# The attention bias of two heads made by VectorE in two instructions, not by GpSimd in one

### What does this kernel compute?

```python
rel = pos[:, None] - pos[None, :]
slopes = 2.0 ** (-8.0 * (np.arange(H, dtype=np.float32) + 1) / H)
bias = slopes[:, None, None] * (-np.abs(rel).astype(np.float32))[None, :, :]
mask = (rel >= 0) & (rel < 128)
scores = np.where(mask, scale * (q @ k.T) + bias[None], -1000000000.0)
attn = exp(scores - max); attn = attn / (attn.sum(-1) + 1e-9)
x = attn @ v                                       # 2304 tokens x 512
out = sum over e of p[:, e] * (relu(x @ w1[e]) @ w2[e])      # 4 experts of 512 x 1024 x 512
# then the slotted mixture: softmax over tokens, 8 small experts, softmax back
```

### Which lines change?

The one GpSimd instruction that multiplied the distances by two slopes, both operands broadcast, becomes two VectorE instructions, one for each head, with the slope as a per-partition scalar. In the lead the biases come one step later in the program, at the end of VectorE's step; in the expert loop they stay at piece 2, after `mask_min` and ahead of `inverse`.

```diff
         def bias_at(v):
-            n = (v + 9) // ATT
-            return n if (v + 9) % ATT == 0 and 0 < n <= KD else None
+            n = (v + 8) // ATT
+            return n if (v + 8) % ATT == 0 and 0 < n <= KD else None
 ...
-            def pair_bias(p, n, buf, freed):            # GpSimd
-                i = head(p, n)
-                pool.wait_ge(s_neg, FROM + freed)
-                pool.nop(nofuse=True)
-                pool.tensor_tensor(bias[buf][:, :, :],
-                                   relm[:, :].unsqueeze(1).broadcast_to([P, 2, BAND + WIN]),
-                                   slopes[:, bass.ds(2 * i, 2)].unsqueeze(2).broadcast_to([P, 2, BAND + WIN]),
-                                   ALU.mult).then_inc(s_bias, 1)
 ...
+            def pair_bias(p, n, buf, freed):            # VectorE
+                i = head(p, n)
+                dve.wait_ge(s_neg, FROM + freed)
+                dve.nop(nofuse=True)
+                for h in range(2):
+                    ins = dve.tensor_scalar(bias[buf][:, h, :], relm[:, :],
+                                            slopes[:, bass.ds(2 * i + h, 1)], None, ALU.mult)
+                ins.then_inc(s_bias, 1)
+
+            dve.wait_ge(s_const, 3 + H)
+            dve.wait_ge(s_rel, 4)
+            pair_bias(0, 0, 0, 0)
 ...
                         for s_ in body_steps(p, e, last, MASK_AT, t):
                             mask_min(*s_, False)
+                        if t == 2 and p + 1 < PASSES and (p + 2 < PASSES or not last):
+                            n = KD * (p + 1) + e + 1
+                            pair_bias(p + 2 if last else p + 1, n, 0, place(n, 0))
                         for s_ in body_steps(p, e, last, INV_AT, t):
                             inverse(*s_, False)
 ...
                 if 0 <= j < LEAD:
                     inverse(*step(j), True)
+                n = bias_at(v)
+                if n is not None:
+                    pair_bias(n // KD, n, n % 2, place(n - 1, 0))
```

More of the change, by code:

```diff
@@ L785, in x_rest @@
                                    xT_hi[:, :, n, :].bitcast(F32), ALU.subtract).then_inc(s_xlop, 1)
-            pool.wait_ge(s_const, 3 + H)
-            pool.wait_ge(s_rel, 4)
-            pair_bias(0, 0, 0, 0)
             for v in range(FIRST, LEAD):
-                n = bias_at(v)
-                if n is not None:
-                    pair_bias(n // KD, n, n % 2, place(n - 1, 0))
                 j = v + LEAD_N
@@ L820, in expert @@
                         if p + 1 < PASSES:
-                            n = KD * (p + 1) + e + 1
-                            if t == 2 and (p + 2 < PASSES or not last):
-                                pair_bias(p + 2 if last else p + 1, n, 0, place(n, 0))
                             if last and t == COMB_AT[0]:
```

### Where does the old version spend its time?

The page is one execution under the profiler, slowest core; times in us unless marked ns, Lnnn a source line. Parts: engine busy times, 40 slices in busy tenths (PEclk is TensorE's granted clock), DMA queues, the critical chain, the costliest instruction groups (busy, mean ns, idle before and its releaser), DMA issues.

```text
span 948.2 us, 18256 instructions
## 1 busy us (share of the span) xinstructions
PE 927.7 (98%) x5997; PEld 782.2 (82%) x5997; DVE 565.5 (60%) x1111; ACT 450.9 (48%) x1018; POOL 630.6 (67%) x566
## 2 busy tenths in 40 slices
PE   8999999999999999999999999999999999999994
PEld 5588888888888888888888888888888989897532
DVE  5876656655656775655655655865656565655702
ACT  5855455445545664544544544654444444433312
POOL 5988676676679796676676679886666667651000
PEclk9999999999999999999999999999999999999998
DMA  7722241241231331331231311213241314147896
GB/s 297 272 85 81 83 147 48 91 141 45 95 138 46 102 133 45 95 139 44 99 133 44 103 56 46 88 67 134 67 133 66 133 66 135 47 153 275 347 394 249
DMA packets 32659, 117.69 MB, mean 124 GB/s; under 512 B 3040, under 2 KB 3168, under 8 KB 32608
## 3 DMA queue, kind: packets, MB, share of 16 engines
q1 hardware_dynamic: 32608, 117.03, 34.4%
HBM read 112.30 MB, written 4.72 MB: 123 GB/s over the span
## 4 chain that ended last, share of the span: by engine, by line
PE 87%; POOL 3%; DMA 2%; DVE 2%; ACT 1%; issue 1%; SPq 0%; DVEq 0%; ACTq 0%; POOLq 0%
PE banks L1557 41%; PE banks L1538 35%; DMA slot_w<-m2w 2%; PE banks L1398 2%; PE banks L1448 1%; PE banks L1461 1%; PE banks L1428 1%; PE banks L1690 1%; PE banks L1502 1%; PE banks L1616 1%; PE banks L1425 1%; POOL h_lo L768 0%; PE banks L1671 0%; POOL pr L717 0%; POOL xT_lo L784 0%
## 5 line engine op out<-in xcount | busy, mean ns | idle before, releaser
L1207 DVE SCALAR_TENSOR_TENSOR acc<-banks,prob,acc 128x512 f32<-128x512 f32 x288 | 215.5, 748 | 201.9 <-PE banks L1557 201.4
L1557 PE MATMUL banks<-w_hi,h_hi 128*128 128x512 f32 x576 | 228.6, 397 | 0.3 <-POOL h_lo L768 0.3
L1557 PE MATMUL banks<-w_hi,h_lo 128*128 128x512 f32 x576 | 228.4, 397 | 0.0
L1557 PE MATMUL banks<-w_lo,h_hi 128*128 128x512 f32 x576 | 227.2, 394 | 0.0
L768 POOL TENSOR_TENSOR h_lo<-c,h_hi 128x384 fp32r<-128x384 f32 x141 | 152.5, 1097 | 106.2 <-ACT c L960 105.9
L748 POOL TENSOR_TENSOR ws_lo<-w_sum,ws_hi 128x1024 fp32r<-128x1024 f32 x47 | 113.5, 2415 | 66.4 <-ACT ws_hi L934 66.4
L958 ACT ACTIVATE h_hi<-c 128x384 fp32r<-128x384 f32 x141 | 73.3, 520 | 152.2 <-PE banks L1557 81.8
L1557 PEld LDWEIGHTS banks<-w_hi,h_lo 128*128 128x128 f32 x576 | 107.9, 187 | 23.4
L1538 PE MATMUL banks<-xT_lo,ws_hi 128*128 128x384 f32 x376 | 126.4, 336 | 0.0
L1538 PE MATMUL banks<-xT_hi,ws_lo 128*128 128x384 f32 x376 | 125.9, 335 | 0.0
L1538 PE MATMUL banks<-xT_hi,ws_hi 128*128 128x384 f32 x376 | 125.8, 335 | 0.0
(11 more groups left out here) (196 smaller groups left out, 1537.4 us busy)
## 6 DMA issues: line engine op xcount, KB each, us to landing
w_raw<-w SPq DMA_DIRECT2D x96, 512.0 KB, 3.7
slot_w<-m2w SPq DMA_DIRECT2D x4, 2048.0 KB, 11.8
early<-m2w SPq DMA_DIRECT2D x12, 512.0 KB, 5.4
early<-m2w SPq DMA_DIRECT2D x3, 2048.0 KB, 12.0
qk_a<-qk_t SPq DMA_DIRECT2D x10, 576.0 KB, 6.2
v_a<-v_n SPq DMA_DIRECT2D x10, 576.0 KB, 7.1
qk_b<-qk_t SPq DMA_DIRECT2D x10, 576.0 KB, 7.7
v_b<-v_n SPq DMA_DIRECT2D x10, 576.0 KB, 5.2
```

The costliest lines, as they stand in the source:

```text
L1207: dve.scalar_tensor_tensor(acc[:, tile, :], ps_y[tt % 2][:, :], prob[:, tile, bass.ds(e, 1)], acc[:, tile, :], ALU.mult, ALU.add).then_inc ...
L1557: ins = pe.matmul(ps_y[tt % 2][:, :], hh[:, f, tt * P:(tt + 1) * P], wp[u % 2][:, f, :], start=m == 0, stop=m == 3 * FT - 1)
```

### What were the times without the change?

| what | value |
|---|---|
| time, median of 3 runs | 949.41 us |
| time of the profiled execution, and its span | 950.01 us, 948.2 us |
| busy: TensorE, VectorE, ScalarE, GpSimd | 927.7, 565.5, 450.9, 630.6 us |
| TensorE busy in 0 to 18, 18 to 36, 36 to 58 us | 15.38, 17.21, 19.86 us |
| GpSimd busy in the same three stretches | 9.06, 14.35, 21.85 us |
| TensorE busy in 126 to 320 us | 194.00 us of 194.00 us |
| TensorE's waits for others in 75 to 830 us | 0.5 us in all |
| bias instructions on GpSimd | 12, of 1.252 to 1.965 us, from 4.2 to 492.0 us |

### What did the forecast say?

TensorE was taken to bound nearly all of the kernel, with only the lead, the first 58 us, able to move. 0.4 us won and about 0.1 us lost made 0.3 us faster: 949.1 us, between 948.2 and 950.5 us.

### Faster or slower?

The kernel needs nearly the same time, 0.32% more.

The changed kernel takes 952.97 us (median of 7 executions, 951.46 to 953.27) against 949.38 us before (7 executions, 949.01 to 949.98). The ratio is 1.0032 with a 95% interval of 1.0021 to 1.0044: the change makes the kernel slower, by about 3.6 us here and by 3.2 us in a second measurement (952.83 against 949.66 us).

The account below looks back on a forecast made before the run.

Parts of the forecast that it names:

- That the expert loop wins and loses nothing: Expert loop, seven of twelve biases: moving them buys and costs nothing, as TensorE is busy and GpSimd and VectorE have idle time.
- That VectorE's pair costs 0.9 us, of which the idle time of 0.48 us and later waits absorb all but 0.1 us: Lead: two 320-column instructions at 0.45 us each; the last pair slips some 0.4 us, mostly absorbed; about 0.1 us lost.
- the strongest way to the other side: Lead: instructions held beside busy GpSimd, three pairs about 2.2 us each, TensorE stalls perhaps 0.7 us each; about 951.3 us.
- That 0.3 to 0.5 us comes back because VectorE's subtraction of 1.63 us gets shorter once GpSimd's bias beside it is gone: Lead, GpSimd's 1.97 us bias at 36.75 us removed: VectorE's earlier reciprocal lets the next GpSimd instruction start 0.3 to 0.5 us sooner.
- That a short wait costs only itself: Lead, not stated in the prediction: waits were priced only as time, such as TensorE stalls of perhaps 0.7 us each.

### Why was the prediction wrong?

The forecast was no change, 949.1 us within 948.2 to 950.5 us; the measured time is 952.97 us. The main cause is two pairs of bias instructions in the lead, the fourth and the fifth: VectorE's instructions on them were held beside a busy GpSimd, 2.18 and 1.91 us a pair against 0.68 us with GpSimd idle. They cost the lead 1.7 us, and the same in each of three traces in which the clock stayed whole. With these two pairs alone put back on GpSimd the kernel took 949.41 us against 949.66 us before, and the loss was gone.

*That the expert loop wins and loses nothing* was right. With only the loop's biases on VectorE the kernel took 949.66 us against 949.95 us; six of the seven pairs there took 0.67 or 0.68 us. One was held beside GpSimd and took 1.85 us, but TensorE had work throughout and didn't wait for it.

*That VectorE's pair costs 0.9 us, of which the idle time of 0.48 us and later waits absorb all but 0.1 us* is the step that failed: it priced the pair by its columns and put the wait for GpSimd at nothing. The 0.9 us was too much for the instructions (0.68 us), and left out what they wait for. In the first profile of the changed kernel each of the four held instructions ends 0.18 or 0.19 us after the GpSimd instruction beside it, and GpSimd worked without a gap there, so one pair was held twice. The Trainium skill, page "SBUF — State Buffer", section "Who interferes with whom", says that VectorE and GpSimd share a pair of ports, that a `tensor_scalar` in its two-port mode and a VectorE instruction with two inputs in SBUF both contend with GpSimd (the latter only with a GpSimd instruction that reads SBUF), and that whoever comes later is blocked fully. The traces agree: the pair with one tensor operand went from 0.68 to 2.18 us, one with two operands from 1.01 to 2.51 us. Which mode the instruction ran in, no trace here shows. The rows before the change had the warning, an 18-column scalar instruction of 1.10 us beside a busy GpSimd. The prediction named it as the strongest way to the other side and priced it at 951.3 us, with three pairs held; two were (the third took 0.69 us), so the mechanism was seen and given too little weight. That a pair of 0.68 us, not held, would have been absorbed at these two places is not shown: no run has one there.

*That 0.3 to 0.5 us comes back because VectorE's subtraction of 1.63 us gets shorter once GpSimd's bias beside it is gone* was wrong as well: it took 1.51 us. The other GpSimd instruction beside it, the difference of tokens, set its end: it ended at 36.79 us before and 37.30 us after, the subtraction at 37.61 and 38.10 us, 0.82 and 0.80 us later. Where no GpSimd instruction ran beside it, in the second profile of the changed kernel, it took 0.95 us. By the same sign the 1.97 us bias had itself waited for VectorE: it ended 1.11 us after the subtraction, and takes 1.25 us with no one in its way. The row was read in the wrong direction.

*That a short wait costs only itself* was assumed silently. In the changed kernel TensorE waits 0.80 and 1.14 us within 5 us. In one trace its granted clock then stayed whole; in another it fell to 0.52 between 36 and 38 us. Executions with a mean clock of 0.994 were four of seven, and five of six when it was measured again. The kernel before has the first of the two waits too, and none of its 40 executions beside the experiments shows a clock under 0.996.

What each costs is read inside each trace, from VectorE's reciprocal ahead of the fourth pair to GpSimd's clearing of the accumulator at the end of the lead:

| kernel | reciprocal, us | clearing, us | between, us |
|---|---|---|---|
| before | 29.38 | 62.83 | 33.45 |
| whole lead back on GpSimd | 29.26 | 62.73 | 33.47 |
| fourth and fifth pair back on GpSimd | 29.02 | 62.48 | 33.46 |
| changed, first profile | 28.57 | 63.74 | 35.17 |
| changed, loop back on GpSimd | 28.40 | 63.58 | 35.18 |
| changed, idle transposes in the waits | 28.05 | 63.24 | 35.19 |
| changed, second profile (clock fell) | 29.31 | 65.11 | 35.80 |

The two held pairs cost 1.7 us with the clock whole, and its fall another 0.6 us. The ends of the lead alone mislead, since the executions reach the reciprocal at different times, up to 1.3 us apart in these traces: TensorE's transposes at the start get faster sooner in some executions than in others, also of the same kernel, and no run here shows why.

The sum in an execution whose clock falls is 1.7 us for the held pairs, 0.6 us by the clock, and 0.6 us between the span and the measured time, 2.9 us of the 3.2 to 3.6 us. The last term wasn't tried: it goes with GpSimd making no bias at all, not with the held pairs, since with the loop's biases back on GpSimd the pairs were held as long and the term was gone. With idle transposes in the waits no execution had a clock under 0.996, and the kernel took 952.15 us against 949.66 us before; there the sum is 1.7 and 0.6 us of 2.5 us.

### What carries over to other kernels?

Before moving work between VectorE and GpSimd, look at what the other engine is running at the place of arrival: operations on SBUF tiles of both took turns here, and a 0.34 us instruction took as long as the GpSimd instruction that it met still had to run, and a little more. An instruction whose duration in the trace is far too long for its size, beside the other engine, is the sign to look for, and the one that ends shortly after the other is the one that waited. In a stage without slack price a wait also by what it may do to TensorE's clock, and look at the clock and span of every execution, since one profile can be of the luckier group. Compare two traces by the time between the same two instructions in each, around the place that changed: here the end of the lead alone showed half of the loss.

### What did the runs show of the hardware?

- Held VectorE and GpSimd instructions alternate: with GpSimd busy without a gap, VectorE's two instructions of a pair each waited for one GpSimd instruction, and each ended 0.18 or 0.19 us behind it (one-operand form).
- The time that is measured exceeds the span by 1.74 to 1.86 us in the kernel before and in the three experiments in which GpSimd still makes some of the biases, and by 2.05 to 2.51 us in the changed kernel and the two experiments in which it makes none. What this is made of was not tried.
- The clock fell in some executions and not in others of the same kernel, after the same 1.14 us wait.
- At the start of the kernel four transposes of 128 x 128 took 1.11 us, and 0.66 us from 8.6 to 11.0 us on, by the execution; two executions of one kernel were 0.74 us apart by 11 us, nearly all through it.
